# Gram products spread over six steps, and a numerator summed by an adding DMA in feed-forward layer 0

## What was changed

The Gram products of tile tau + 2 were four fills, one in each of four steps of tile tau; they are now issued in half fills: half, half, whole (two halves), half, half, whole, over six steps. The scaling of a fill follows its second half, and both transposes of n_mat come in one step, the seventh (the eighth in tile 0), instead of in two earlier ones.
In feed-forward layer 0 the numerator a0 + a1 h + (a2 + a3 h) h2 was made with three VectorE instructions (two in `above`, one in `ratio`). Now ScalarE makes the line a0 + a1 h (one more ScalarE instruction a step), VectorE makes the cubic part with one product, and GpSimd issues a DMA that adds the cubic part to the line in SBUF (128x1024 float32, 512 KB). `ratio` is then one plain product, and waits for that DMA. The two readers of h_ps on VectorE are gone; h_read comes from ScalarE's Abs. `unit` (the Newton factor) comes ahead of `ratio`.

```diff
+GRAM_FIRST = ((), ((0, 0),), ((0, 1),), ((1, 0), (1, 1)), ((2, 0),), ((2, 1),), ((3, 0), (3, 1)), ())
+GRAM = (((0, 0),), ((0, 1),), ((1, 0), (1, 1)), ((2, 0),), ((2, 1),), ((3, 0), (3, 1)), (), ())
...
-                    if tau + 2 < T and 0 <= fill < 4:
-                        gram_fill(tau + 2, fill)
+                    if tau + 2 < T:
+                        for f, c2 in (GRAM if tau else GRAM_FIRST)[s]:
+                            gram_fill(tau + 2, f, (c2,))
...
-                    if tau + 2 < T and 0 <= fill < 4:
-                        scale_gram(tau + 2, fill)
+                    if tau + 2 < T:
+                        for f, c2 in (GRAM if tau else GRAM_FIRST)[s]:
+                            if c2 == 1:
+                                scale_gram(tau + 2, f)
...
-                    if fill == 3 and tau + 2 < T:
+                    if s == (7 if tau == 0 else 6) and tau + 2 < T:
                         turn_n(tau + 2, 0, half_k)
-                    if fill == 4 and tau + 2 < T:
                         turn_n(tau + 2, half_k, C)
...
+            def numerator(dt, n):
+                e = n % 2
+                pool.wait_ge(line_ready, DT * dt + n + 1)
+                pool.wait_ge(cubic_ready, DT * dt + n + 1)
+                pool.sem_inc(pool_passed, 1)
+                nc.gpsimd.dma_start(val[:, e], pa[:, e], accum_op=ALU.add).then_inc(num_added, 16)
...
                     act_fn(sq[:, e], h, ACT.Square)
-                    act_fn(den[:, e], h, ACT.Abs, scale=cf[:, 4:5]).then_inc(abs_ready, 1)
                     act_fn(pa[:, e], h, ACT.Identity, scale=cf[:, 3:4], bias=cf[:, 2:3]).then_inc(lead_ready, 1)
+                    if warm:
+                        act.wait_ge(g_lo_ready, DT * dt + n - 1)
+                    act_fn(val[:, e], h, ACT.Identity, scale=cf[:, 1:2], bias=cf[:, 0:1]).then_inc(line_ready, 1)
+                    act_fn(den[:, e], h, ACT.Abs, scale=cf[:, 4:5]).then_inc(h_read, 1)
...
-            def above(dt, n):
+            def cubic(dt, n):
                 e = n % 2
                 dve.wait_ge(lead_ready, DT * dt + n + 1)
-                dve_tt(pa[:, e], pa[:, e], h_ps[e][:], ALU.mult).then_inc(inner_ready, 1)
-                dve.wait_ge(inner_ready, DT * dt + n + 1)
-                dve_stt(val[:, e], pa[:, e], cf[:, 1:2], h_ps[e][:], ALU.add, ALU.mult).then_inc(h_read, 1)
+                dve_tt(pa[:, e], pa[:, e], sq[:, e], ALU.mult).then_inc(cubic_ready, 1)
...
                 dve.wait_ge(rec_ready, DT * dt + n + 1)
-                dve.wait_ge(h_read, DT * dt + n + 1 + 2)
                 if layer == 0:
-                    dve_stt(val[:, e], val[:, e], cf[:, 0:1], rec[:, e], ALU.add, ALU.mult).then_inc(ratio_ready, 1)
+                    dve.wait_ge(num_added, 16 * DT * dt + 16 * n + 16)
...
+                dve_tt(val[:, e], val[:, e], rec[:, e], ALU.mult).then_inc(ratio_ready, 1)
...
-                    ratio(layer, dt, n)
-                    if following == 1:
-                        clipped(dt, n + 1)
-                    corrected(layer, dt, n)
+                    if layer == 0:
+                        unit(layer, dt, n)
+                        ratio(layer, dt, n)
+                        if following == 0:
+                            cubic(dt, n + 1)
...
+                    corrected(dt, n)
                     if following == 0:
                         below(dt, n + 1)
                         low_part(dt, n)
-                        above(dt, n + 1)
```

More of the change, by code:

```diff
@@ L342, in keep_warm, with gram_fill @@
                     nc.tensor.matmul(side_ps[:], busy[:, 0:P], busy, start=True, stop=True)
-            def gram_fill(j, f):
+            def gram_fill(j, f, chunks=range(2)):
                 cp, r = f // 2, f % 2
                 if r == 0:
-                    for c2 in range(2):
+                    for c2 in chunks:
                         pe.wait_ge(kq_loaded[slot(j, 2 * cp + c2)], 32 * (j // RING) + 32)
-                if j >= 2:
+                if j >= 2 and 0 in chunks:
                     pe.wait_ge(gram_used, 4 * j + f)
@@ L360, in gram_fill @@
                                                     start=True, stop=True)
-                last.then_inc(gram_done, 1)
+                if 1 in chunks:
+                    last.then_inc(gram_done, 1)
             def k_state(tau, c, g):
@@ L464, in _ @@
                     q = index(tau, c, g)
-                    fill = s - (1 if tau == 0 else 0)
                     if tau and s == 0:
@@ L777, in feed_forward @@
         h_done, h_read = sem("h_done"), sem("h_read")
-        abs_ready, lead_ready = sem("abs_ready"), sem("lead_ready")
+        line_ready, lead_ready = sem("line_ready"), sem("lead_ready")
+        cubic_ready, num_added = sem("cubic_ready"), sem("num_added")
+        pool_passed = sem("pool_passed")
         exp_ready, clip_ready, one_ready = sem("exp_ready"), sem("clip_ready"), sem("one_ready")
         q_ready, ln_ready, rec_ready = sem("q_ready"), sem("ln_ready"), sem("rec_ready")
-        inner_ready, ratio_ready, unit_ready = sem("inner_ready"), sem("ratio_ready"), sem("unit_ready")
+        ratio_ready, unit_ready = sem("ratio_ready"), sem("unit_ready")
         g_ready = sem("g_ready")
@@ L833, in _ @@
             sp.wait_ge(o_stored, 16 * (2 * T + KT))
+        @block.gpsimd
+        def _(pool):
+            def numerator(dt, n):
[4 more added lines that the diff above has]
+                nc.gpsimd.dma_start(val[:, e], pa[:, e], accum_op=ALU.add).then_inc(num_added, 16)
+            with pool.Fori(0, T // 2) as dt:
+                for n in range(DT):
+                    numerator(dt, n)
         @block.tensor
@@ L894, in _, with front @@
             act_fn = nc.scalar.activation
-            def front(layer, dt, n):
+            def front(layer, dt, n, warm=True):
                 e = n % 2
@@ L961, in two_tiles @@
                     if following is not None:
-                        front(following, dt, n + 1)
+                        front(following, dt, n + 1, not (first and n == 0))
                     if following == 1:
@@ L989, in _ @@
             act.wait_ge(coef_made, 2)
-            front(0, 0, 0)
+            front(0, 0, 0, False)
             logarithm(0, 0, 0)
@@ L1013, in below @@
                 e = n % 2
-                dve.wait_ge(abs_ready, DT * dt + n + 1)
+                dve.wait_ge(h_read, DT * dt + n + 1 + 2)
                 dve_stt(den[:, e], sq[:, e], cf[:, 6:7], den[:, e], ALU.mult, ALU.add).then_inc(q_ready, 1)
-            def above(dt, n):
+            def cubic(dt, n):
                 e = n % 2
                 dve.wait_ge(lead_ready, DT * dt + n + 1)
-                dve_tt(pa[:, e], pa[:, e], h_ps[e][:], ALU.mult).then_inc(inner_ready, 1)
-                dve.wait_ge(inner_ready, DT * dt + n + 1)
-                dve_stt(val[:, e], pa[:, e], cf[:, 1:2], h_ps[e][:], ALU.add, ALU.mult).then_inc(h_read, 1)
+                dve_tt(pa[:, e], pa[:, e], sq[:, e], ALU.mult).then_inc(cubic_ready, 1)
             def clipped(dt, n):
@@ L1039, in ratio, with unit @@
                 dve.wait_ge(rec_ready, DT * dt + n + 1)
-                dve.wait_ge(h_read, DT * dt + n + 1 + 2)
                 if layer == 0:
-                    dve_stt(val[:, e], val[:, e], cf[:, 0:1], rec[:, e], ALU.add, ALU.mult).then_inc(ratio_ready, 1)
+                    dve.wait_ge(num_added, 16 * DT * dt + 16 * n + 16)
                 else:
-                    dve_tt(val[:, e], val[:, e], rec[:, e], ALU.mult).then_inc(ratio_ready, 1)
-            def corrected(layer, dt, n):
+                    dve.wait_ge(h_read, DT * dt + n + 1 + 2)
+                dve_tt(val[:, e], val[:, e], rec[:, e], ALU.mult).then_inc(ratio_ready, 1)
+            def unit(layer, dt, n):
                 e = n % 2
+                dve.wait_ge(rec_ready, DT * dt + n + 1)
                 if layer == 0:
@@ L1052, in corrected @@
                     dve_stt(den[:, e], sq[:, e], 1.0, rec[:, e], ALU.add, ALU.mult).then_inc(unit_ready, 1)
+            def corrected(dt, n):
+                e = n % 2
                 dve.wait_ge(ratio_ready, DT * dt + n + 1)
@@ L1070, in two_tiles @@
                     following = layer if n + 1 < DT else after
-                    ratio(layer, dt, n)
-                    if following == 1:
-                        clipped(dt, n + 1)
-                    corrected(layer, dt, n)
+                    if layer == 0:
[3 more added lines that the diff above has]
+                            cubic(dt, n + 1)
+                        else:
+                            clipped(dt, n + 1)
+                    else:
+                        ratio(layer, dt, n)
+                        if following == 1:
+                            clipped(dt, n + 1)
+                        unit(layer, dt, n)
+                    corrected(dt, n)
                     if following == 0:
@@ L1097, in _ @@
             dve.wait_ge(coef_made, 2)
+            cubic(0, 0)
```

(1 more changed line is left out.)

## The program it belongs to

```python
for t in range(S):                       # k_n: keys, normalised
    y[:, :, t] = q[:, :, t] @ state
    v_old = k_n[:, :, t] @ state
    state += beta_t * outer(k_n[:, :, t], v_t - v_old)
x = y as (3072, 384)
# feed-forward layer 0
h = x @ w_in
P = a[0] + a[1] * h + a[2] * h2 + a[3] * h3      # h2 = h*h, h3 = h*h*h
Q = 1.0 + abs(b[0]) * abs(h) + abs(b[1]) * h2
x = (P / (Q + 1e-06)) @ w_out
# feed-forward layer 1, with its own weights
h = x @ w_in
x = (h * tanh(log1p(exp(min(h, 20))))) @ w_out
```

## Baseline

| quantity | value |
|---|---|
| profiled execution: its own time / span of the profile | 1156.6 us / 1154.8 us |
| busy over the span: PE, DVE, ACT, POOL | 90%, 81%, 63%, 16% |
| delta rule | about 0 to 302 us |
| time from one tile's first x_mat transpose (L654) to the next: tiles 1, 2, 3 (with Gram products of a later tile) | 46.3, 45.0, 43.9 us |
| the same for tile 4 (no Gram products) | 32.7 us |
| chain that ended last: DVE, PE | 35%, 34% |
| DMA queues used | two hardware ones and two of instructions; GpSimd issues no DMA |
| PEclk from 360 us on | 0.97 to 1.00 of full speed |

### One profiled run, no edit

One profiled execution on the slowest core, in us unless ns is written; L12 is line 12 of the kernel. 1 busy time (PEld: TensorE's weight loads), 2 busy tenths in 40 slices (PEclk: granted clock), 3 DMA queues, 4 the chain that ended last, 5 costly groups with the idle time before them and its releaser, 6 DMA issues.

```text
span 1154.8 us, 24086 instructions
## 1 busy us (share of the span) xinstructions
PE 1039.5 (90%) x10274; PEld 823.8 (71%) x10280; DVE 935.9 (81%) x996; ACT 727.5 (63%) x943; POOL 185.2 (16%) x332
## 2 busy tenths in 40 slices
PE   4487788988888999999999999899999999999997
PEld 2365565766666777777877778678888888888886
DVE  4965555456399999999999999999788887878785
ACT  1133434455487787777868778777766767667664
POOL 5088886582000000000000000000000000000000
PEclk6579989799899999999999999999999999999999
DMA  7823434223300010100101002240100101010000
GB/s 173 234 58 99 112 100 126 60 71 113 111 28 28 1 55 1 55 0 0 54 0 55 1 18 96 79 136 1 43 12 1 55 0 54 0 55 1 28 1 28
DMA packets 28192, 61.82 MB, mean 54 GB/s; under 512 B 3648, under 2 KB 11328, under 8 KB 28096
## 3 DMA queue, kind: packets, MB, share of 16 engines
q1 hardware_dynamic: 27584, 59.13, 17.0%
q10 hardware_dynamic: 512, 1.31, 0.5%
HBM read 46.27 MB, written 14.16 MB: 52 GB/s over the span
## 4 chain that ended last, share of the span: by engine, by line
DVE 35%; PE 34%; issue 3%; ACT 2%; DVEq 0%; ACTq 0%
PE o_ps L838 6%; PE o_ps L840 6%; PE o_ps L839 6%; PE h_ps L839 6%; PE h_ps L838 6%; PE h_ps L840 6%; DVE val L1023 5%; DVE val L1042 5%; DVE val L1055 5%; DVE g_lo L1061 5%; DVE den L1015 5%; DVE den L1050 5%; DVE pa L1021 5%; PE h_ps L882 0%; ACT den L902 0%
## 5 line engine op out<-in xcount | busy, mean ns | idle before, releaser
L911 ACT ACTIVATE g_hi<-val 128x1024 fp32r<-128x1024 f32 x96 | 102.0, 1062 | 100.1 <-DVE val L1055 94.0
L838 PE MATMUL o_ps<-g_hi,w_hi_late 128*128 128x512 f32 x288 | 116.7, 405 | 20.8 <-DVE g_lo L1061 20.7
L1055 DVE SCALAR_TENSOR_TENSOR val<-den,val 128x1024 f32<-128x1024 f32 x96 | 117.7, 1226 | 10.3
L838 PE MATMUL o_ps<-g_hi,w_hi_early 128*128 128x512 f32 x288 | 114.5, 398 | 12.8 <-ACT stage L948 9.2
L1061 DVE SCALAR_TENSOR_TENSOR g_lo<-val,g_hi 128x1024 fp32r<-128x1024 f32 x96 | 117.6, 1225 | 1.6 <-ACT g_hi L911 1.5
L838 PE MATMUL h_ps<-x_hi,w_hi_early 128*128 128x512 f32 x288 | 112.9, 392 | 2.0 <-DVE val L1023 2.0
L838 PE MATMUL h_ps<-x_hi,w_hi_late 128*128 128x512 f32 x288 | 112.5, 391 | 1.6 <-DVE w_lo_late L87 1.6
L839 PE MATMUL o_ps<-g_lo,w_hi_late 128*128 128x512 f32 x288 | 113.5, 394 | 0.0
L840 PE MATMUL o_ps<-g_hi,w_lo_early 128*128 128x512 f32 x288 | 113.4, 394 | 0.0
L840 PE MATMUL o_ps<-g_hi,w_lo_late 128*128 128x512 f32 x288 | 113.3, 394 | 0.0
L839 PE MATMUL o_ps<-g_lo,w_hi_early 128*128 128x512 f32 x288 | 113.3, 393 | 0.0
(11 more groups left out here) (114 smaller groups left out, 2226.3 us busy)
## 6 DMA issues: line engine op xcount, KB each, us to landing
w_raw<-w SPq DMA_DIRECT2D x16, 768.0 KB, 5.0
kv_run<-kv_n SPq DMA_DIRECT2D x24, 384.0 KB, 3.7
x_raw<-x_dram SPq DMA_DIRECT2D x12, 768.0 KB, 5.7
kq<-kq_t SPq DMA_DIRECT2D x44, 192.0 KB, 5.1
x_dram<-stage SPq DMA_DIRECT2D x12, 384.0 KB, 4.3
x_dram<-stage SPq DMA_DIRECT2D x6, 768.0 KB, 4.2
out<-stage SPq DMA_DIRECT2D x5, 768.0 KB, 4.1
k_norm<-kv_n SPq DMA_DIRECT2D x4, 768.0 KB, 7.3
```

What stands on the lines that cost most here:

```text
L838: nc.tensor.matmul(dst, hi, rhs_hi, start=first, stop=False)
L911: act_fn(g_hi[:, n % 2], val[:, n % 2], ACT.Copy, scale=-1.0).then_inc(g_hi_ready, 1)
L1055: dve_stt(val[:, e], den[:, e], 2.0, val[:, e], ALU.subtract, ALU.mult).then_inc(g_ready, 1)
```

## On the chip

The kernel now needs 0.56% less time.

The changed kernel takes 1145.04 us (median of 15 runs, 1140.23 to 1150.23) against 1151.24 us for the kernel before on the same chip: ratio 0.9944, 95% interval 0.9927 to 0.9962, so 4 to 8 us faster. The forecast was 1139 us with a range of 1116 to 1188.

What follows compares the result with a forecast made beforehand. The prediction took layer 0 as bound by VectorE, busy 425.12 of 436.72 us. About -12 us for layer 0 and -2 us for the Gram products led to 1139 us, range 1116 to 1188.

Steps and rivals of the forecast that it cites:

- The new cycle: Layer 0 step: unit, ratio, cubic, corrected, below, Ln, Exp, about 8.25 us instead of 8.67, saving 20 us in 48 steps.
- The floor of 8.27 us: Feed-forward steps: none can go below layer 1's 396.93 / 48 = 8.27 us, so layer 0 has at most 40 us to give.
- What ScalarE's copies and splits give back: Layer 0: output copies and splits on ScalarE, hidden before, delay the cubic product and give back some 8 us.
- forecast of -12 us for layer 0: Feed-forward layer 0: 20 us saved by the shorter step, some 8 us given back, about -12 us.
- The adding DMA: Layer 0, between cubic and the next ratio: perhaps 5.5 us against a gap of about 5.9 us.
- It just fits: Layer 0: the adding DMA, perhaps 5.5 us, lands within the about 5.9 us between cubic and the next ratio.
- The rival forecast: Layer 0: DMA takes 7 us, cycle DMA, ratio, cubic 9.4 us a step, about 1183 us; chance of slower 0.34.
- The Gram part: Delta rule: Gram products cost no less, only smoother; say -2 us.
- GpSimd's inverse starts later but has time: Delta rule: the inverse on GpSimd starts later under the new Gram schedule but still has time; no size of its own.
- the forecast gain of smoother fills: Delta rule: perhaps 1 us of the Gram products' cost goes in each of four tiles.
- 11 to 13 us above tile 4: Delta rule: tiles with Gram products are separated from tile 4 by 11 to 13 us in the table.

## Review

### Why the prediction was right about layer 0 and wrong about the Gram part

The kernel became 0.56% faster (ratio 0.9944, interval 0.9927 to 0.9962) because feed-forward layer 0 gave about 13 us, and moving the Gram products and their transposes took about 4 us of it back. Measured apart, the feed-forward part has ratio 0.9888 (0.9857 to 0.9920) and the Gram part 1.0034 (1.0010 to 1.0058).

- **The new cycle, forecast at 8.25 us a step against 8.67 before.** Right in mechanism: VectorE lost one of seven instructions, but `above` had also covered Ln and Exp on ScalarE. The step is now unit, ratio, cubic, corrected, below on VectorE and then Ln, Exp on ScalarE, with VectorE idle 1.15 us. It measured 8.14 us, because the five VectorE instructions took 5.83 us, where 5 x 1.19 = 5.95 had been taken. That is 0.53 us in 48 steps, 25.4 us, where 20 were forecast. The floor of 8.27 us that the forecast gave for any step was too high: it was the mean of layer 1 with all its disturbances, and TensorE without a wait goes from one step's first matmul to the next in 8.16 us, in both layers. The new cycle happens to meet that limit, so little more was to be had in an undisturbed step.
- **What ScalarE's copies and splits give back, forecast at 8 us without a row behind it.** Layer 0 went from 447.7 to 434.6 us, so 25.4 - 13.1 = 12.3 us were given back. With the adding DMA left out layer 0 took 430.0 us, so 4.6 of it is the DMA, for which nothing had been put down; the remaining 7.7 us goes with waits like this one of the changed kernel's VectorE. ScalarE's output copy (L972, started at 607.26 us) put its `pa` late, and VectorE stood before `cubic`:

```profile
610.86 1.23 DVE L1045 TENSOR_TENSOR pa<-pa,sq 128x1024 f32<-128x1024 f32 x1 [1.12 <-ACT pa L922]
```

  VectorE waited for ScalarE's `pa` 16 times in layer 0, 24.4 us in all, 7.6 of them once. ScalarE was without work for only 0.58 us of an undisturbed step, and three such copies in a row moved its next instructions by 1.4 us. Taking these copies away was not tried, so for the 7.7 us the cause rests on the trace. So the forecast of -12 us for layer 0 was met partly by luck: 5 us more saved by the step, and 4.6 us lost to the DMA.
- **The adding DMA, estimated at 5.5 us against a gap of 5.9 between `cubic` and the `ratio` that needs its sum.** "It just fits" was right, and by as little: `cubic` ended 5.78 us ahead of `ratio` (586.47 and 592.25 us), GpSimd issued the DMA 0.56 us after that end, and it landed 4.6 us after its issue, as the median of 48 for 512 KB. The DMA was 0.9 us shorter than estimated, but the time to its issue had not been counted, and 0.6 us of room was left. What was not forecast are the two steps in which it was issued behind a tile's store and load and, once, the first weights of layer 1; there it came late. The rival forecast, a DMA of 7 us that sets the pace of every step, did not happen: with no DMA at all the step stayed at 8.14 us. (By its own terms that rival came to about 1184 us, not 1183.) The Trainium skill, in "DMA: Bandwidth & Descriptors", section "Anatomy of one DMA — SWDGE (gpsimd) path", gives about 2.0 us plus bytes over 436 GB/s for a DMA from GpSimd, which for 512 KB would be an estimate of 3.2 us. The DMA of this case, which also adds to its target, took 1.4 us more, and the measured 4.6 us decides. No run here has the plain DMA of that size from GpSimd.
- **The Gram part, forecast at -2 us: the step that failed**, in the words "GpSimd's inverse starts later but has time". It had not. In the kernel before GpSimd took 36.6 to 37.2 us for each of its first four inverses and 40.4 us for the last, which must be ready when tile 4 ends, and tile 4 is the short one, with no Gram products, 32.7 us. That last inverse ran from 226.33 to 266.71 us and was wanted at 269.64: 2.9 us of room. The first instruction of that inverse on GpSimd, the last one, and VectorE's transpose that needs it, before:

```profile
226.33 0.24 POOL L201 TENSOR_TENSOR inv_t<-n_turned,inv 128x31 f32<-128x31 f32 x1 [8.61 <-issue]
...
266.46 0.25 POOL L204 TENSOR_TENSOR inv<-inv,inv_t 128x31 f32<-128x31 f32 x1
...
269.64 2.10 DVE L654 STREAM_TRANSPOSE x_mat<-inv 128x512 f32<-128x512 f32 x2
```

  and changed, behind the transposes of n_mat:

```profile
228.37 1.95 DVE L648 STREAM_TRANSPOSE n_turned<-n_mat 128x512 f32<-128x512 f32 x2
...
230.45 0.24 POOL L203 TENSOR_TENSOR inv_t<-n_turned,inv 128x31 f32<-128x31 f32 x1 [7.54 <-issue]
...
270.30 0.25 POOL L206 TENSOR_TENSOR inv<-inv,inv_t 128x31 f32<-128x31 f32 x1
```

  VectorE stood 4.64 us before the last x_mat, and everything behind it. Counted from the start of tile 4, the last inverse began 10.7 us ahead in the kernel before (226.33 and 236.99 us) and 2.7 us ahead in the changed one (230.45 and 233.14 us): 8 us later, where 2.9 were free. The kernel before with nothing but the transposes moved to the seventh step took ratio 1.0042 (1.0024 to 1.0060) and had the same kind of wait, 6.36 us. With the new schedule in every tile but the last that makes Gram products, the Gram part alone had ratio 1.0000 (0.9982 to 1.0019), and the whole change 0.9906 (0.9882 to 0.9930). So the loss is the late start of the last inverse, and the half fills are neutral within 2 us; the forecast gain of smoother fills, about 1 us a tile, isn't seen in the total. (The tiles with Gram products had been put 11 to 13 us above tile 4; measured it is 11.2 to 13.6.)

So the forecast of -12 us for layer 0 met -13.1 (11 to 13 over all profiles), and -2 for the Gram part met about +4: 1139 us was forecast and 1145 measured, which is a little under half of the gain. The two parts measured apart would come to about -9 us and the whole change gave -6 (4 to 8); the intervals leave room for this difference, and no run looks for a cause of it.

### What to carry to other kernels

When work of a slow helper engine is started later, compare its whole duration with the time from that start to the use in the shortest stage, not with the average stage: here an inverse of 40.4 us, started 10.7 us ahead of a last tile of 32.7 us, had 2.9 us to spare, and a start 8 us later made VectorE wait. A late start is also handed on to the helper's next piece of work. When an instruction is taken off the busiest engine, look at what it was covering; the new step is the longest cycle through all engines (here 8.14 us through VectorE and ScalarE), and never less than the busiest other engine needs (here TensorE, 8.16 us). An adding DMA can take an elementwise sum off VectorE if the step leaves it room: here 5.8 us for 0.6 us to its issue and 4.6 us to its landing. With 0.6 us to spare, its landing must also be looked at in the few steps in which large loads are issued.

### What the runs showed of the hardware

A DMA that adds 128x1024 float32 (512 KB) from SBUF to SBUF, issued by GpSimd, occupies GpSimd for 0.86 us and lands 4.6 us after its issue (median of 48, shortest 4.5); one that was issued behind several 768 KB transfers of SyncE's queue took 9.9 us. VectorE was not slowed by it: its six instructions take 1.22 to 1.28 us each and repeat after 8.14 us with and without the DMA.

VectorE instructions of 128x1024 float32 that do not wait started 1.14 us apart in this step (1.21 us behind `below`), though each is recorded with 1.22 to 1.28 us. A step of 36 matmuls of 128x512 in float32r parts took TensorE 8.16 us at a granted clock of 1.00, in both layers.
